# First keys' maxima taken from PSUM, the first query tile in two parts, and value tiles kept in SBUF

### What does this kernel compute?

```python
k_sum = k.reshape(B, H, S // 32, 32, D).max(axis=3)       # 24 summaries of keys
v_sum = v.reshape(B, H, S // 32, 32, D).mean(axis=3)
scores_l = scale * q @ k.T         where |i - j| < 16, else -1e9
scores_s = scale * q @ k_sum.T + log(32)
a = softmax(concat([scores_l, scores_s]))
x = (a @ concat([v, v_sum])).reshape(B * S, H * D)        # 1536 x 512
x = (silu(x @ w_gate) * (x @ w_val)) @ w_out              # 512 -> 1536 -> 512
h = x @ w_in                                              # 512 -> 2048
out = (P(h) / (Q(h) + 1e-6)) @ w2_out                     # P cubic, Q quadratic in |h|
```

### What was edited?

There are three parts.

- The maxima of the first batch's keys are taken by VectorE straight from the transposed keys in PSUM, half a tile at a time, into `k_half`, and joined across partition halves with `k_other`. Before, they were taken from `kT` after the copies. The copies to `kT` of the tiles behind the first are made later, between the first groups' work, and the first six transposed halves have banks of their own.
- The first query tile is loaded in two parts of 128 queries each, with a signal for each; the first scores wait for the first part alone.
- Value tiles no longer go through `nat`. They are loaded once, 128 rows by partition, into a part of the weights' place (`v_nat`) and stay there for the attention; each group's 96 rows are copied from there to `v_win` by one to two DMAs from SBUF to SBUF. The value sums read `v_nat` too, and the first batch's sums go behind the first group's transposes. Since `v_nat` lies in columns 512 to 1536 of the gate and value weights, 1,024 columns instead of 768 of each are loaded behind the attention, in two parts.

TensorE's fillers behind the first query tile go from 9 to 1 for each second half.

```diff
-        W_PARTS = [(0, 2 * P), (2 * P, F1 // 2), (F1 // 2, F1)]
+        W_PARTS = [(0, 2 * P), (2 * P, 4 * P), (4 * P, 8 * P), (8 * P, F1)]
+        v_nat = [gv_raw[:, n, 4 * P:4 * P + 2 * DM].rearrange("p (s n) -> p s n", s=2) for n in range(V_TILES)]
...
+        FIRST_BANKS = [4, 5, 6, 7, 4, 5, 3, 2]
...
+                if tiles[m] == FIRST_QUERIES:
+                    for part, signal in enumerate((q_first_in, nat_in[m % NAT])):
+                        sp.dma_start(split_nat[m % NAT][part * PART:(part + 1) * PART],
+                                     rows[:, part * P:(part + 1) * P].rearrange("h (p r) d -> p r h d", r=2)
+                                     ).then_inc(signal, 16)
...
             def load_values(g):
-                b, i = divmod(g, NG)
                 if g >= VS:
                     sp.wait_ge(o_ready, g - VS + 1)
-                ks = window_start(i)
-                sp.dma_start(v_win[0:TK, g % VS, :].rearrange("p (h d) -> p h d", h=H),
-                             v[b, :, ks:ks + TK, :].rearrange("h t d -> t h d")
-                             ).then_inc(v_in[g % VS], 16)
+                for row, rows, n, s, p in window_pieces(g):
+                    sp.wait_ge(v_nat_in[2 * n + s], 16)
+                    sp.dma_start(v_win[row:row + rows, g % VS, :], v_nat[n][p:p + rows, s, :]
+                                 ).then_inc(v_in[g % VS], 16)
+
+            def load_value_tile(n):
+                b, t = divmod(n, NTILE)
+                for s in range(2):
+                    at = t * TILE + s * P
+                    sp.dma_start(v_nat[n][:, s, :].rearrange("p (h d) -> p h d", h=H),
+                                 v[b, :, at:at + P, :].rearrange("h p d -> p h d")).then_inc(v_nat_in[2 * n + s], 16)
...
-            loads += [by_need(max(g - VS + 1, -1), g + 1, "values", g) for g in range(N_G)]
+            loads += [by_need(max(g - VS + 1, -1), g + 1 if g else 0, "values", g) for g in range(N_G)]
+            loads += [(-1, -1, "value tile", t) for t in range(NTILE)]
+            loads += [(b * NG - 6 + t, b * NG, "value tile", b * NTILE + t) for b in range(1, B) for t in range(NTILE)]
...
+            for s in range(VS):
+                sp.wait_ge(v_in[s], values_landed(N_G - VS + s))
             for i in range(2, len(W_PARTS)):
                 load_gate(i)
                 load_val(i)
...
+            def half_maxima(t, r):
+
+                dve.wait_ge(qk_ready, 2 * t + r + 1)
+                nc.vector.reduce_max(k_half[:, r, :, t * (TILE // BLOCK):(t + 1) * (TILE // BLOCK)],
+                                     qk_bank(bank_of["k", 0, t, r]).rearrange("p h (n j) -> p h n j", j=BLOCK // 2),
+                                     AX_X).then_inc(k_half_max, 1)
...
+            def join_maxima(r):
+                at = slice(r * D, (r + 1) * D)
+                dve.wait_ge(k_shifted[r], 1)
+                nc.vector.tensor_tensor(k_sum[at, 0], k_half[at, r], k_other[at], ALU.max
+                                        ).then_inc(k_summed, HP * NTILE // 2)
...
-                        keep_going(9 if half[0] == "q" else 2)
+                        keep_going(2 if half[0] == "k" else 1)
             scores(0)
             scores(1)
-            pe.wait_ge(consts_ready, 1)
-            for half in halves_at(-1):
-                if half[0] == "v":
-                    use_half(half)
             scores(2)
-            for half in halves_at(0):
-                use_half(half)
             for g in range(N_G):
                 transpose_probs(g)
...
                 if g >= 1:
                     weigh_values(g - 1)
+                if g == 0:
+                    pe.wait_ge(consts_ready, 1)
+                    for half in halves_at(-1):
+                        if half[0] == "v":
+                            use_half(half)
+                    for half in halves_at(0):
+                        use_half(half)
```

More of the change, by code:

```diff
@@ L94, in attention_and_two_layers @@
         gv_raw = raw[:, gv_at:gv_at + 2 * KT * F1].rearrange("p (m f) -> p m f", m=2 * KT)
+        V_TILES = B * NTILE
+        assert V_TILES <= 2 * KT and 4 * P + 2 * DM <= F1
+        v_nat = [gv_raw[:, n, 4 * P:4 * P + 2 * DM].rearrange("p (s n) -> p s n", s=2) for n in range(V_TILES)]
         out_at = FT2 * DM
@@ L124, in attention_and_two_layers @@
         probs = carve(3 * HP * KEYS).rearrange("p (s h c) -> p s h c", s=3, h=HP)
+        k_half = carve(2 * HP * NS).rearrange("p (r h n) -> p r h n", r=2, h=HP)
+        k_other = carve(HP * NS).rearrange("p (h n) -> p h n", h=HP)
         pT = sb("pT", [P, 2, HP, P])
@@ L137, in attention_and_two_layers @@
         masks = sb("masks", [P, 3, KEYS], BF16)
-        avg = sb("avg", [P, NTILE, NS])
+        avg = sb("avg", [P, NK, NS])
         bias = sb("bias", [P, 3, HP])
@@ L189, in attention_and_two_layers @@
         v_in = [sem(f"v_in{i}") for i in range(VS)]
+        v_nat_in = [sem(f"v_nat_in{n}") for n in range(2 * V_TILES)]
         qk_ready = sem("qk_ready")
@@ L193, in attention_and_two_layers @@
         k_summed = sem("k_summed")
+        k_half_max = sem("k_half_max")
+        k_shifted = [sem(f"k_shifted{i}") for i in range(2)]
+        q_first_in = sem("q_first_in")
         q_copied = sem("q_copied")
@@ L267, in attention_and_two_layers @@
         START = FIRST_TURNS + [("v", n) for n in range(NTILE)]
+        FIRST_BANKS = [4, 5, 6, 7, 4, 5, 3, 2]
+        FIRST_QUERIES = ("q", 0, 0)
+        PART = P // 2
         def halves(kind, n):
@@ L292, in attention_and_two_layers @@
         order = [(g, half) for g in range(-1, N_G) for half in halves_at(g)]
-        tiles = [half[:3] for _, half in order if half[3] == 0]
+        tiles = [half[:3] for _, half in order if half[3] == 0 and half[0] != "v"]
         number = {tile: m for m, tile in enumerate(tiles)}
@@ L302, in nat_read @@
         def nat_read(m):
-            kind, b, t = tile = tiles[m]
-            return (v_summed, NK * b + 2 * t + 2) if kind == "v" else (qk_ready, turned[(*tile, 1)] + 1)
+            return (qk_ready, turned[(*tiles[m], 1)] + 1)
         def by_parity(kind, b, t):
@@ L313, in keys_copied @@
             if b:
-                return [(k_copied, 3 * NTILE + NK * (b - 1) + 2 * t + r + 1)]
-            return [(k_copied, 3 * t + 2 + r)] + ([(k_odd_copied, t + 1)] if r else [])
+                return [(k_copied, 7 + NK * (b - 1) + 2 * t + r + 1)]
+            if t == 0:
+                return [(k_copied, 2 * r + 2)]
+            if t == 1:
+                return [(k_copied, 7), (k_odd_copied, 1)] if r else [(k_copied, 6)]
+            return [(k_odd_copied, 2 * r + 3)]
         bank_before = {n: max((i for i in range(n) if bank_number(i) == bank_number(n)), default=None)
@@ L321, in window_start, with window_pieces, values_landed @@
             return min(max(TQ * i - WINDOW, 0), S - TK)
+        def window_pieces(g):
+            b, i = divmod(g, NG)
+            pieces, row = [], 0
+            while row < TK:
+                half, p = divmod(window_start(i) + row, P)
+                rows = min(P - p, TK - row)
+                pieces.append((row, rows, b * NTILE + half // 2, half % 2, p))
+                row += rows
+            return pieces
+        def values_landed(g):
+            return 16 * sum(len(window_pieces(e)) for e in range(g % VS, g + 1, VS))
         block = ctx.enter_context(nc.Block())
@@ L330, in load_tile @@
                     sp.wait_ge(*nat_read(m - NAT))
-                rows = {"q": q, "k": k, "v": v}[kind][b, :, t * TILE:(t + 1) * TILE, :]
-                if by_parity(kind, b, t):
+                rows = {"q": q, "k": k}[kind][b, :, t * TILE:(t + 1) * TILE, :]
+                if tiles[m] == FIRST_QUERIES:
[3 more added lines that the diff above has]
+                                     ).then_inc(signal, 16)
+                elif by_parity(kind, b, t):
                     sp.dma_start(split_nat[m % NAT], rows.rearrange("h (p r) d -> p r h d", r=2)
@@ L369, in by_need @@
             def by_need(free, need, what, n):
-                return max(free, need - (5 if what == "tile" else 3)), need, what, n
+                return max(free, need - (4 if what == "tile" else 3)), need, what, n
             loads = [by_need(-2 if m < NAT else last_use[tiles[m - NAT]], first_use[tiles[m]], "tile", m)
                      for m in range(len(tiles))]
-            loads += [by_need(max(g - VS + 1, -1), g + 1, "values", g) for g in range(N_G)]
-            for _, _, what, n in sorted(loads, key=lambda load: (load[0], load[1], load[2] == "tile", load[3])):
+            loads += [by_need(max(g - VS + 1, -1), g + 1 if g else 0, "values", g) for g in range(N_G)]
+            loads += [(-1, -1, "value tile", t) for t in range(NTILE)]
+            loads += [(b * NG - 6 + t, b * NG, "value tile", b * NTILE + t) for b in range(1, B) for t in range(NTILE)]
+            for _, _, what, n in sorted(loads, key=lambda load: (load[0], load[1], load[2] != "values", load[3])):
```

(112 more changed lines are left out.)

12 lines of the change are left out of this document (6 added, 6 removed).

### What did one profiled run look like?

One profiled execution on the slowest core, in us unless ns is written; L12 is line 12 of the kernel. 1 busy time (PEld: TensorE's weight loads), 2 busy tenths in 40 slices (PEclk: granted clock), 3 DMA queues, 4 the chain that ended last, 5 costly groups with the idle time before them and its releaser, 6 DMA issues.

```text
span 639.2 us, 10288 instructions
## 1 busy us (share of the span) xinstructions
PE 625.1 (98%) x3718; PEld 510.8 (80%) x3719; DVE 384.7 (60%) x596; ACT 354.8 (56%) x723; POOL 361.8 (57%) x304
## 2 busy tenths in 40 slices
PE   7989999999999999999999999999999999999998
PEld 4776768888888888888888887888888888888886
DVE  4787742222242222242222269999889988888886
ACT  5987732222232222232222368887787777887775
POOL 4756844444444444444444456777777666677663
PEclk9999999999999999999999999999999999999999
DMA  9999896000000000000000050000010000100001
GB/s 247 213 213 215 232 387 278 1 0 0 0 1 0 0 0 0 0 0 0 0 0 0 20 211 0 3 1 0 1 66 2 1 0 2 43 24 0 1 2 66
DMA packets 56180, 35.61 MB, mean 56 GB/s; under 512 B 38224, under 2 KB 48464, under 8 KB 55632
## 3 DMA queue, kind: packets, MB, share of 16 engines
q1 hardware_dynamic: 56144, 35.13, 19.1%
HBM read 31.98 MB, written 3.15 MB: 55 GB/s over the span
## 4 chain that ended last, share of the span: by engine, by line
PE 87%; DVE 5%; DMA 3%; POOL 2%; ACT 1%; issue 1%; SPq 0%; DVEq 0%; ACTq 0%; POOLq 0%
PE psum L1127 16%; PE psum L1129 16%; PE psum L1128 16%; PE psum L1210 6%; PE psum L1212 6%; PE psum L1211 6%; PE psum L1100 5%; PE psum L1102 5%; PE psum L1101 5%; DMA raw<-in_moe_w_val 1%; PE psum L1088 1%; DMA arena<-in_v 1%; PE psum L1070 1%; DMA arena<-in_q 1%; PE psum L1035 1%
## 5 line engine op out<-in xcount | busy, mean ns | idle before, releaser
L1127 PE MATMUL psum<-xh,w_in 128*128 128x512 f32 (+1 forms) x480 | 187.3, 390 | 1.1 <-ACT arena L632 0.8
L1128 PE MATMUL psum<-xl,w_in 128*128 128x512 f32 (+1 forms) x480 | 186.8, 389 | 0.0
L1129 PE MATMUL psum<-xh,w_in 128*128 128x512 f32 (+1 forms) x480 | 186.8, 389 | 0.0
L479 POOL TENSOR_TENSOR w_o<-raw,w_o 128x512 fp32r<-128x512 f32 x84 | 108.7, 1295 | 118.4 <-ACT w_o L661 85.8
L878 DVE TENSOR_TENSOR arena<-psum,arena 128x512 f32<-128x512 f32 x36 | 24.9, 691 | 189.8 <-PE psum L1129 189.8
L479 POOL TENSOR_TENSOR w_in<-raw,w_in 128x1024 fp32r<-128x1024 f32 x35 | 83.9, 2397 | 73.3 <-ACT w_in L608 73.3
L1127 PEld LDWEIGHTS psum<-xh,w_in 128*128 128x128 f32 x480 | 90.1, 188 | 20.6 <-POOL w_in L479 1.2
L1129 PEld LDWEIGHTS psum<-xh,w_in 128*128 128x128 f32 x480 | 90.1, 188 | 18.7
L1128 PEld LDWEIGHTS psum<-xl,w_in 128*128 128x128 f32 x480 | 90.1, 188 | 18.6
L661 ACT CAST w_o<-raw 128x512 fp32r (+1 forms) x36 | 22.4, 624 | 125.8 <-PE psum L1102 125.8
L556 POOL TENSOR_TENSOR arena<-arena 128x512 f32<-128x512 f32 x48 | 62.3, 1298 | 44.0 <-ACT arena L735 44.0
(11 more groups left out here) (91 smaller groups left out, 1007.6 us busy)
## 6 DMA issues: line engine op xcount, KB each, us to landing
arena<-in_v SPq DMA_DIRECT2D x24, 192.0 KB, 5.9
arena<-in_moe_w_in SPq DMA_DIRECT2D x1, 4096.0 KB, 19.9
raw<-in_moe_w_out SPq DMA_DIRECT2D x1, 3072.0 KB, 12.2
out<-raw SPq DMA_DIRECT2D x12, 256.0 KB, 2.2
arena<-in_k SPq DMA_DIRECT2D x4, 512.0 KB, 5.7
raw<-in_moe_w_out SPq DMA_DIRECT2D x4, 512.0 KB, 9.4
raw<-in_moe_w_out SPq DMA_DIRECT2D x1, 2048.0 KB, 11.8
raw<-in_q SPq DMA_DIRECT2D x3, 512.0 KB, 6.5
```

Source lines behind the costliest of these rows:

```text
L479: nc.gpsimd.tensor_tensor(dst[LO], src, dst[HI].bitcast(F32), ALU.subtract).then_inc(lo_done, 1)
L1127: mm(bank, wh, xh[:, m, tok], start=(m == 0), stop=False)
L1128: mm(bank, wh, xl[:, m, tok], start=False, stop=False)
L1129: last = mm(bank, wl, xh[:, m, tok], start=False, stop=(m == KT - 1))
```

### How long did it take before?

| what | value |
|---|---|
| median of 3 runs | 641.63 us |
| the profiled execution | 641.32 us, span 639.2 us |
| TensorE busy over the span | 625.1 us (98%) |
| VectorE, ScalarE, GpSimd busy | 384.7, 354.8, 361.8 us |
| DMA packets | 56180, of them 38224 under 512 bytes; 35.61 MB |
| TensorE busy, 0 to 10 us / 10 to 20 us | 7.61 / 8.45 us |
| TensorE busy, 20 to 25 / 25 to 30 / 30 to 35 us | 4.35 / 5.00 / 3.15 us |
| TensorE busy, 40 to 50 / 50 to 60 us | 9.42 / 8.75 us |
| TensorE busy, 60 to 80 / 80 to 90 us | 19.38 / 8.80 us |
| granted TensorE clock | 1.00 in all these stretches |

### What was predicted before the run?

The prediction took full DMA engines to bound the first 87 us and TensorE the two layers behind the attention. 641.6 us + 0.5 (later start) - 4.5 (less DMA waiting) = 637.6 us, range 635.0 to 640.4.

### Did it help?

The kernel now needs 0.61% more time.

The changed kernel takes 644.99 us (median of 6 runs, 644.47 to 646.52) against 641.4 us for 6 runs of the kernel before beside it: a ratio of 1.0061, 95% interval 1.0048 to 1.0073. It is 3.6 us slower, where I had forecast 4.0 us faster.

What follows compares the result with a forecast made beforehand.

Steps and rivals of the forecast that it cites:

- the DMA engines bound the start: First 87 us: DMA engines full, share 1.11 from 10 to 20 us and 0.99 from 30 to 35 us, mostly 256-byte pieces.
- the earlier maxima: At the start: maxima from PSUM bring first scores some 3 us earlier, given no value since the next gate is data.
- 0.5 us later by bytes: Third query tile lands near 21.5 to 23 us by bytes, so the group loop gets going about 0.5 us later.
- 4.5 us less waiting in the loop: Attention's group loop and late weights: some 5 us of waiting hang on DMA, of which 4.5 us are gained.
- The one long step: Group loop's fourth step: 4.62 us against 2.34, with 1.85 us of waiting for the window of values; 2.3 us to gain.
- windows in 2 KB rows are cheap: Windows' 4.6 MB in 256-byte pieces become copies in 2 KB rows; the remaining loads should fit under the groups.
- The strongest way to the other side: Small copies land late behind big loads, or half-clock TensorE for two groups costs 5 us: 642.5 us; slower had chance 0.09.

### Why was the prediction wrong?

I had added 0.5 us for a later start and taken off 4.5 us for shorter waits in the loop behind it. The start came 3.07 us later and the loop took 0.57 us longer; both terms failed.

The main cause: the first 5 MB of queries, keys and values come in more slowly, so that the third query tile, which gates the first weighed values, is taken up at 24.73 us instead of 21.67; and the 4.5 us that I expected back behind it never came. Of the 3.64 us by which the last group is late, 3.07 us are there at the first group, and the 24 groups take 63.99 us against 63.42. That the late start is carried to the end is read from these times and from the chain of waits, and no run shows it: with value tiles in 512-byte pieces the first values came 1.57 us earlier and the kernel took 649.17 us (its windows need more copies as well), and with the first query tile in one DMA they came 0.89 us earlier and it took 645.29 us.

- **That the DMA engines bound the start: right.** I gave the earlier maxima no value since the next gate is data. First scores start at 12.80 us instead of 14.30 (1.5 us earlier, not 3), and the first values are weighed 3.07 us later all the same. With the value path alone, and the maxima as before, the kernel takes 644.5 us, no more and no less than with both (there a part of the late start is the clock's: the third query tile lands at 23.8 us and is taken up at 25.49, behind work at half clock).
- **The term "0.5 us later by bytes": the step that failed first.** I worked it out from the rates of a stretch with 512-byte value pieces and took 256-byte pieces for a little slower. From 12 to 17 us the changed kernel has, in packets, MB and the queue's share of 16 engines,

```profile
DMA packets 4279, 1.10 MB, mean 219 GB/s; under 512 B 4278, under 2 KB 4278, under 8 KB 4278
...
q1 hardware_dynamic: 4278, 1.08, 133.5%
```

  where the kernel before had, from 11.4 to 16 us, with most pieces of 512 bytes,

```profile
DMA packets 3269, 1.37 MB, mean 298 GB/s; under 512 B 1146, under 2 KB 3269, under 8 KB 3269
```

  In the first 20 us both finished as many packets (13,132, and 13,084 before), but with 4.29 MB in them instead of 4.90: the pace hung on the pieces more than on the bytes. With value tiles loaded in 512-byte pieces again, the third query tile was taken up 1.56 us earlier (23.17 us); with the first query tile in one DMA, 0.88 us earlier (23.85). With both it landed at 22.4 us, against 24.69 in the changed kernel and 21.63 before: 2.3 of the 3.06 us; the rest was not told apart. The Trainium skill, "DMA: Bandwidth & Descriptors", Specifications, gives 512 bytes as the smallest transfer that reaches line rate; the 219 against 298 GB/s go that way, though no run shows the line rate itself. The Trainium skill, "DMA: Bandwidth & Descriptors", Rules for kernel authors, advises against two transfers to partition halves, as they serialize; the query tile in two parts agrees, with its 0.88 us.
- **The term "4.5 us less waiting in the loop": failed too, and is the larger miss.** It measured 0.57 us more, 5.1 of the 7.6 us between forecast and outcome. The one long step did go: from group 3 to 4 it takes 2.77 us instead of 4.70. But from group 4 to 7 it takes 10.20 us instead of 8.22, with a query tile late at 37.81 us and a key tile at 39.64, and from group 7 to 11 11.82 instead of 10.04, where windows wait in one queue with the second batch's value tiles (that this is why was argued from the chain, not tried). From group 11 to 23 1.2 us come back (32.22 against 33.46), as the first weights land sooner behind it.
- **The reason behind that term, "windows in 2 KB rows are cheap": half right.** From 69 to 73.9 us almost only copies run in the changed kernel, and from 65 to 69 us only window loads in the kernel before:

```profile
q1 hardware_dynamic: 315, 0.49, 34.0%
```

```profile
q1 hardware_dynamic: 1670, 0.42, 46.7%
```

  That is 0.340 x 16 x 4.9 us / 238 rows (the other 77 packets are 4 bytes), about 110 ns for a 2 KB row, and 0.467 x 16 x 4 us / 1,670 = 17.9 ns for a 256-byte piece, so 143 ns for the same 2 KB. The row is a quarter cheaper, not several times. With the windows loaded from HBM again, and all else as changed, the kernel takes 644.95 us, the same time within the noise: what DMA time is saved, 100.3% against 88.3% of the first 80 us, is not turned into time. The Trainium skill, "DMA: Bandwidth & Descriptors", Why small descriptors are slow (HBM only), says that copies from SBUF to SBUF don't suffer the penalty of small pieces; the traces here differ. Where value tiles were loaded in 512-byte pieces, the windows were copied from SBUF in 256-byte pieces, and from 73.5 to 80 us almost only these run:

```profile
q1 hardware_dynamic: 2445, 0.60, 46.9%
```

  That is 0.469 x 16 x 6.5 us / 2,445 = 20.0 ns for a piece, no less than the 17.9 ns from HBM, and 160 ns for eight of them against 110 for the row.
- **The strongest way to the other side: half named.** I gave 642.5 us for small copies that land late, or for half the clock at the start. Windows late at groups 9 and 10 are in the chain (0.70 and 0.68 us), and the clock does fall (0.90 from 10 to 20 us, 0.85 from 20 to 25; part of the time at 1.2 GHz), but TensorE waits for query tiles behind it, so it costs nothing that shows. In one of the six executions the mean granted clock was 1.000 (0.992 to 0.997 in the others), and it took 645.18 us, no less than they did. The slow loads, which came first, weren't in the sentence.
- **A gate I had not counted.** The first weights are cut at 68.21 us instead of 64.55, 3.66 us later, since their loads stand in the queue behind windows that wait for group 11, which is 4.88 us late; in both kernels the last group comes 21.8 us after this cut. With the first query tile in one DMA alone, the loop was 2.2 us ahead at group 11, ScalarE then waited 2.04 us for the weights, and the time stayed at 645.29 us; with the weights one group earlier as well the last group came at 88.80 us instead of 90.01, and the time was 643.47 us, 2.6 us over the kernel before instead of 3.6 (the intervals of the two overlap).

Not the cause: the order of the list (with tiles five groups ahead the waits for the query and the key tile went, others came in their place, and it took 645.29 us), and the cut of value tiles into halves (loaded whole, a piece still takes 25 ns). The maxima and the query parts without the value path take 645.09 us, but by a wait that the changed kernel doesn't have: the third query tile's place comes free with the value sums, which had moved, and its load is issued at 20.34 us instead of 16.27.

### What carries over to other kernels?

Where a start is bound by loads, count the pieces as well as the bytes: 1.5 MB in pieces of half the size cost 1.56 us of the start here, while scores that started 1.5 us earlier gave nothing. Before counting on a transfer that is made cheaper, find what else waits in the same queue, and which loads behind it (here the first weights) become the gate once the first is gone. And an earlier start is worth nothing until the next gate, here a query tile and then the weights, moves too.

### What did the runs show of the hardware?

A 256-byte piece from HBM takes 17.9 ns in one stretch (65 to 69 us of the kernel before) and 25.0 ns in another (12 to 17 us of the changed one: 1.335 x 16 x 5 us / 4,278), 25.2 ns with the tile loaded whole. Packets of one engine overlap: the shares of the full stretches come to 110 to 135%, so a higher share went with a lower rate (1.33 at 220 GB/s against 1.11 at 271). In the stretch with 25.0 ns an engine finished a piece every 18.7 ns (16 x 5 us / 4,278), so the longer time of a piece is overlap for the most part. With value tiles in 512-byte pieces (12 to 16 us) it was one every 25.9 ns (16 x 4 us / 2,473): nearly twice the bytes in 1.4 times the time. Copied from SBUF to SBUF, a 256-byte piece took 20.0 ns and a 2 KB row about 110 ns.

TensorE's granted clock fell to 1.2 GHz at 18 us of the changed kernel, after 0.28 us of work from 14 to 16 us. With value tiles in 512-byte pieces it had 0.33 us of work in the same stretch, and the clock stayed at 1.00 up to 25 us; in one of the six executions of the changed kernel its mean was 1.000. So such a pause didn't bring the lower clock each time.
